# One expert block's second matrix in four transfers, and a moved wait on GpSimd, in a fused attention and mixture-of-experts kernel

### What does this kernel compute?

```python
def _moe2_ref(x, w_skip, w_gate, w1, w2):          # x: 2304 x 512
    out = x.copy()
    do_compute = x @ w_skip > 0
    xc = x[do_compute]
    logits = xc @ w_gate                            # 8 experts
    e_idx = np.argmax(logits, axis=1)
    probs = softmax(logits); gate_w = probs[np.arange(len(xc)), e_idx]
    for e in range(8):
        mask = e_idx == e
        h = np.maximum(xc[mask] @ w1[e], 0.0)       # w1[e]: 512 x 1024
        y[mask] = gate_w[mask, None] * (h @ w2[e])  # w2[e]: 1024 x 512
    out[do_compute] = xc + y
    return out
```

### What was edited?

The load of w2 for block 2 is issued as four transfers of a quarter each, with a semaphore for each; ScalarE waits for each quarter before it rounds it. In block 2 alone, ScalarE makes the first half of `hT_hi` ahead of the fourth part, and VectorE makes the first half of `hT_lo` behind the second part of the rest. On GpSimd the wait for a chunk's scatters is moved from the tick `j == 7` of the next chunk to the tick `j == 1` of the one after it; in the last chunk both are waited for, at `j == 1` and `j == 7`.

```diff
--- before.py
+++ after.py
@@ -262,7 +262,7 @@
         econst0 = sem("econst0")
         w1_in = [sem("w1_in0"), sem("w1_in1")]
         w2_in = [sem("w2_in0"), sem("w2_in1")]
-        w2t_in = sem("w2t_in")
+        w2t_in = [sem(f"w2t_in{k}") for k in range(4)]
         w2hi_ok = sem("w2hi_ok")
         w2lo_ok = sem("w2lo_ok")
         hThi_ok = [sem("hThi0_ok"), sem("hThi1_ok")]
@@ -340,7 +340,7 @@
         def w2_there(eng, b, bh, slot_):
 
             if third(b):
-                eng.wait_ge(w2t_in, 16)
+                eng.wait_ge(w2t_in[0], 16)
             elif slot_ % 2 == 0 and not (isinstance(b, int) and b == 0):
                 eng.wait_ge(w2_in[0], loaded(bh, slot_) - 16)
             else:
@@ -458,7 +458,10 @@
 
             def load_w2t(e):
                 e2 = w2_dram[bass.ds(e, 1), :, :].rearrange("o (f p) n -> p (o f) n", p=P)
-                sp.dma_start(w2t[:, :].rearrange("p (f n) -> p f n", f=EFB), e2).then_inc(w2t_in, 16)
+                to = w2t[:, :].rearrange("p (f n) -> p f n", f=EFB)
+                for k in range(4):
+                    f = slice(2 * k, 2 * k + 2)
+                    sp.dma_start(to[:, f, :], e2[:, f, :]).then_inc(w2t_in[k], 16)
 
             def load_block(b, bh, slot_):
                 e = sp.value_load(eid_i[0:1, bass.ds(b, 1)], min_val=0, max_val=NE - 1)
@@ -912,6 +915,8 @@
             def split_w2(b, bh, slot_, k):
 
                 par = slot_ % 2
+                if k > 0 and third(b):
+                    act.wait_ge(w2t_in[k], 16)
                 if k == 0:
                     w2_there(act, b, bh, slot_)
                     if isinstance(b, int) and b == 0:
@@ -1032,10 +1037,18 @@
             nblk = act.value_load(cbi_i[0:1, NV - 1:NV], min_val=NE, max_val=NBLK)
 
             def expert_block(b, bh, slot_):
-                for k in range(4):
-                    split_w2(b, bh, slot_, k)
-                for half in range(2):
-                    expert_relu(b, half)
+                if third(b):
+                    split_w2(b, bh, slot_, 0)
+                    split_w2(b, bh, slot_, 1)
+                    split_w2(b, bh, slot_, 2)
+                    expert_relu(b, 0)
+                    split_w2(b, bh, slot_, 3)
+                    expert_relu(b, 1)
+                else:
+                    for k in range(4):
+                        split_w2(b, bh, slot_, k)
+                    for half in range(2):
+                        expert_relu(b, half)
                 rows_T_out(b + 1, slot_ + 1)
 
             blocks(act, nblk, expert_block)
@@ -1478,10 +1491,18 @@
             nblk = dve.value_load(cbi_i[0:1, NV - 1:NV], min_val=NE, max_val=NBLK)
 
             def expert_block(b, bh, slot_):
-                for k in range(4):
-                    rest_of_w2(b, slot_, k)
-                for half in range(2):
-                    rest_of_relu(b, half)
+                if third(b):
+                    rest_of_w2(b, slot_, 0)
+                    rest_of_w2(b, slot_, 1)
+                    rest_of_relu(b, 0)
+                    rest_of_w2(b, slot_, 2)
+                    rest_of_w2(b, slot_, 3)
+                    rest_of_relu(b, 1)
+                else:
+                    for k in range(4):
+                        rest_of_w2(b, slot_, k)
+                    for half in range(2):
+                        rest_of_relu(b, half)
                 gate_rows(b, bh, slot_)
 
             blocks(dve, nblk, expert_block)
@@ -1604,7 +1625,9 @@
                 g_lo_out(J)
                 if c > 0 and j == 6:
                     scatter_tokens(c - 1)
-                if c > 0 and j == 7:
+                if c > 1 and j == 1:
+                    all_placed(c - 2)
+                if c == NC - 1 and j == 7:
                     all_placed(c - 1)
                 if c == 1 and j == 1:
                     nc.gpsimd.memset(blank[:, :, :], 0.0).then_inc(blank_ok, 1)
```

### What does the profiler show before the change?

The page is one execution under the profiler, slowest core; times in us unless marked ns, Lnnn a source line. Parts: engine busy times, 40 slices in busy tenths (PEclk is TensorE's granted clock), DMA queues, the critical chain, the costliest instruction groups (busy, mean ns, idle before and its releaser), DMA issues. The chain is left out here.

```text
span 711.5 us, 13645 instructions
## 1 busy us (share of the span) xinstructions
PE 682.2 (96%) x4958; PEld 604.0 (85%) x4958; DVE 488.1 (69%) x940; ACT 357.4 (50%) x784; POOL 254.2 (36%) x231
## 2 busy tenths in 40 slices
PE   6898999999999999999999999999999979999995
PEld 5776898879898989888989888987988969899894
DVE  5797767867776885785786686679589545455352
ACT  5555566555554565456545555453554053443350
POOL 4312342443352343353344344335553331221221
PEclk9899999999999999999999999999999999999998
DMA  9734131151244132125115114102647799999940
GB/s 275 236 101 141 46 98 38 38 98 44 69 91 104 50 78 82 39 63 109 38 38 134 39 37 99 38 1 60 237 140 262 228 392 354 346 345 357 342 176 2
DMA packets 62835, 97.16 MB, mean 137 GB/s; under 512 B 23015, under 2 KB 27111, under 8 KB 62769
## 3 DMA queue, kind: packets, MB, share of 16 engines
q1 hardware_dynamic: 59152, 91.01, 42.0%
q0 software_dynamic: 3168, 4.51, 2.1%
q10 hardware_dynamic: 448, 0.79, 0.4%
HBM read 84.97 MB, written 13.73 MB: 139 GB/s over the span
## 5 line engine op out<-in xcount | busy, mean ns | idle before, releaser
L1552 POOL TENSOR_TENSOR q_sb<-n_sb,r_sb 128x512 f32<-128x512 f32 x72 | 94.3, 1309 | 287.1 <-DVE a_sb L1141 163.0
L628 PE MATMUL Y<-wout_hi,g_hi 128*128 128x512 f32 x272 | 111.6, 410 | 3.2 <-ACT g_hi L885 3.0
L609 PE MATMUL H<-x_hi,win_hi 128*128 128x256 f32 x384 | 112.4, 293 | 2.0 <-DVE x_lo L1075 1.9
L609 PE MATMUL H<-x_hi,win_lo 128*128 128x256 f32 x384 | 108.9, 284 | 0.0
L609 PE MATMUL H<-x_lo,win_hi 128*128 128x256 f32 x384 | 108.8, 283 | 0.0
L628 PE MATMUL Y<-wout_lo,g_hi 128*128 128x512 f32 x272 | 107.3, 395 | 0.0
L1558 POOL TENSOR_TENSOR g_lo<-g_sb,g_hi 128x512 fp32r<-128x512 f32 x68 | 88.2, 1297 | 2.5 <-ACT g_hi L885 1.9
L721 PEld LDWEIGHTS H<-xT,w 128*128 128x128 f32 x768 | 87.6, 192 | 1.0
L721 PE MATMUL H<-xT,w 128*128 128x128 f32 x768 | 88.0, 275 | 0.0
L1121 DVE TENSOR_SCALAR u_sb<-e_sb 128x512 f32<-128x512 f32 x72 | 34.0, 472 | 73.8 <-ACT e_sb L870 73.0
L885 ACT CAST g_hi<-g_sb 128x512 fp32r<-128x512 f32 x68 | 42.2, 620 | 74.6 <-DVE g_sb L1154 72.4
(11 more groups left out here) (205 smaller groups left out, 1408.0 us busy)
## 6 DMA issues: line engine op xcount, KB each, us to landing
w<-moe_w SPq DMA_DIRECT2D x23, 2048.0 KB, 10.9
kT<-k_T SPq DMA_DIRECT2D x32, 256.0 KB, 3.0
vw<-v_w SPq DMA_DIRECT2D x32, 256.0 KB, 3.0
y_rows<-ytile SPq DMA_DIRECT2D x36, 128.2 KB
out_rows<-ytile SPq DMA_DIRECT2D x36, 128.0 KB
win<-moe_w_in SPq DMA_DIRECT2D x8, 512.0 KB, 8.5
qbd<-q_T SPq DMA_DIRECT2D x64, 64.0 KB, 2.6
wout<-moe_w_out SPq DMA_DIRECT2D x8, 512.0 KB, 7.9
```

Source lines behind the costliest of these rows:

```text
L609: last = nc.tensor.matmul(HM3[J % 3][:, f, :], wt[:, j, d, f * P:(f + 1) * P], xt[:, c % 2, d, :], start=(n == 0), stop=(n == 3 * DB - 1))
L628: last = nc.tensor.matmul(Y[t][:, :], gt[:, J % 2, lo:lo + P], wt[:, 2 * j + f, :], start=(j == 0 and f == 0 and wt is wout_hi and gt is g ...
L1552: nc.gpsimd.tensor_tensor(q_sb[:, :], n_sb[:, J % 2, :], r_sb[:, J % 2, :], ALU.mult).then_inc(q_ok, 1)
```

### What were the times without the change?

| | before |
|---|---|
| median of 3 runs | 712.65 us (710.62 to 714.82) |
| the profiled execution | 713.13 us, span 711.5 us |
| TensorE matmul busy | 682.2 us, 96% of the span |
| VectorE / ScalarE / GpSimd busy | 69% / 50% / 36% |
| TensorE busy from 160 to 480 us | 320.00 of 320.00 us |
| TensorE busy, granted clock, 570 to 580 us | 6.08 of 10.00 us, 0.83 |
| DMA busy share, rate, 580 to 640 us | 1.00, 352 GB/s |
| one part of the rest of w2 (VectorE) / one half of hT_lo | 1.22 us / 0.68 us |
| issue of the w2t load, its landing | 559.44 us, 570.2 us |

### What happened to the run time?

The edit saved 0.72% of the run time.

The changed kernel took 706.52 us, median of 5 runs (704.98 to 708.16), against 712.44 us for the kernel before (5 runs, 709.43 to 714.82): a ratio of 0.9928 with a 95% interval of 0.9904 to 0.9952, or 5.1 us less by that ratio (the two medians are 5.9 us apart). Measured again beside each other on another chip, the ratio was 0.9916 (0.9894 to 0.9938). The forecast was 709.0 us in a range of 705.8 to 711.8, with 706.2 us named for the case that the DMA queues had room. The profiled execution took 705.03 us with a span of 703.4 us.

The account below looks back on a forecast made before the run. TensorE, busy 96% of the span, was taken to set the end, with full DMA engines limiting gains from 570 to 680 us. Sum: 712.65 - 1.3 (GpSimd's wait) - 2.3 (block 2) = 709.0 us, range 705.8 to 711.8.

Parts of the forecast that it names:

- the case that the DMA queues had room: Blocks behind block 2: if the DMA queues had room, the full 6.5 us would stay, for 706.2 us.
- GpSimd's wait: Second chunk: GpSimd sits 6.0 us waiting for placed tokens, g_lo reaches TensorE 1.3 us late; all 1.3 us gained and kept.
- Block 2 locally: Block 2: quarters landing one behind the other remove TensorE's 3.92 us wait for hT_lo and about 1.3 us of lower clock.
- What is kept of it: Blocks after block 2: of 5.2 us gained there, 2.3 us stay to the end, as landings hold TensorE back.
- the slack of the tightest block: Late blocks: operands ready at 669.0 where TensorE wants them at 670.43, 1.4 us; in the last block 2.8 us.
- The time from a landing to the operands: After each w2 landing: 1.1 us rounding, four VectorE parts of 1.2 us, 0.7 us of hT_lo, together put at 6.5 us.
- The two premises: From 570 to 680 us: DMA engines are full, and landings stay where they are, 13.2 us apart.
- The way to a slower kernel: Three added issues and smaller transfers delay the weight stream some 2 us; new wait at block 3, about 715 us; slower 0.05.

### Why was the prediction right in kind and too small in size?

The kernel got faster by 5.1 us by the ratio of 0.9928 (the medians are 712.44 and 706.52 us), inside the forecast range and further than the 3.6 us forecast. The main cause: the stall of TensorE at block 2, 3.9 us of waiting for hT_lo (the rest of the ReLU output, an operand of the down matmuls) and 1.6 us of lower clock behind it, is gone, and most of that stays to the end. With the block 2 part alone the kernel took 707.36 us against 711.6, 4.1 us less; with GpSimd's wait alone 710.4 us.

**GpSimd's wait, forecast 1.3 us: right.** The prediction read the 1.3 us for which TensorE waited for g_lo as the whole price of GpSimd's wait for its scatters. Moving the wait alone gave a ratio of 0.9980 (1.4 us), and on another chip 0.9960 (2.8 us, with an interval from 1.4). The chunk in which the wait sat needs 56.7 us with it moved and 57.3 to 58.3 us in five profiles with it in the old place. The gain was carried on: from the second store of rows (204.84 us before, 202.38 after) to the first w1 load behind 540 us both kernels need 338.9 us.

**Block 2 locally, forecast 5.2 us (3.9 of waiting, 1.3 of lower clock): right.** From the end of the up matmuls to the end of the down matmuls block 2 took 11.36 us before and 5.85 after, 5.5 us less. The part at the lower clock is read from the matmuls behind the wait:

```profile
577.25 0.63 PE L739 MATMUL OB<-w2t_lo,hT_hi 128*128 128x512 f32 x1
577.68 0.63 PE L739 MATMUL OB<-w_hi,hT_lo 128*128 128x512 f32 x1
...
579.74 0.39 PE L739 MATMUL OB<-w2t_lo,hT_hi 128*128 128x512 f32 x1
579.97 0.40 PE L739 MATMUL OB<-w_hi,hT_lo 128*128 128x512 f32 x1
```

They start 0.43 us apart at 1.2 GHz and 0.23 us apart at 2.4 GHz. The Trainium skill, "TensorE: Matmul & The Clock Gate", section "Wait — 56ns, not 53.3ns?", gives 426.7 ns and 215.7 ns from start to start for 512 columns at the two levels; the first agrees with this trace, the second is a little under it.

**What is kept of it, forecast 2.3 of 5.2 us: this term was mis-sized.** With the block 2 part alone the kernel gained 4.1 us, with an interval of 2.8 to 5.5. The prediction said that the DMA engines are full from 570 to 680 us and that the landings of the weights stay where they are, so that TensorE could come forward only by the slack of the tightest block, 1.4 to 2.8 us. The time from a landing to the operands was taken as 6.5 us, though its terms add up to 6.6; the trace has 6.5 us from w2's landing to TensorE's start at block 2. The two premises, full engines and landings that stay, rested on a DMA busy share of 1.00 beside about 350 GB/s, and on landings 13.2 us apart. Neither showed a limit. With two thirds of the down matmuls left out of blocks 4 to 11, the landings followed each other every 11.3 us, at 395 GB/s. The loads had been keeping TensorE's pace, since each is issued when TensorE lets go of a buffer. In the changed kernel TensorE let go of the buffers earlier, the loads ran at 390 to 400 GB/s from 570 to 610 us, and the landings came forward with it: the w2 of block 4 landed at 590.12 instead of 595.19 us, that of block 5 at 601.89 instead of 608.44. The Trainium skill, "DMA: Bandwidth & Descriptors", section "Where 436 GB/s comes from", puts the limit for transfers from HBM at about 358 GB/s, the share of one core where two share a stack; 393 to 397 GB/s over 20 us windows here, on one core, are above that. By that figure the queues would have been full as predicted, and the measurement decides against it. The prediction had named this case, queues with room, and priced it at 706.2 us; the measured 706.52 us is near that, in part by luck, since the local gain was a little larger than the 5.2 us in that sum and some of it was given back.

**What of the idea holds.** There is such a limit, but at 395 GB/s, and in the changed kernel it is reached only in blocks 3 to 5, right behind the late start of the stream. Of the 5.5 us, 0 to 1.9 us are given back there: in a second profile of the changed kernel the down matmuls of block 3 took 7.76 us instead of 5.9, with a wait of 1.2 us for hT_lo behind a w2 that landed late, while the first had no such wait; with the four transfers alone 1.3 us were given back, 0.7 us of them waiting for gathered rows. Such losses, unequal from execution to execution, can account for the step from the 5.5 us of the trace to the 4.1 us of the times; that they do wasn't shown. And TensorE could not come much further in the profile that tests it: with 7.4 us of its matmuls taken out of blocks 3 and 4, the profiled kernel reached the end of block 5 only 0.2 us earlier (45.2 against 45.4 us from the end of block 2's up matmuls), with 4.5 us of waits for hT_lo and for gathered rows and a lower clock in their place.

**The way to a slower kernel** that the prediction named, the weight stream delayed by smaller transfers and a new wait at block 3, was seen in part: the wait at block 3 exists, but it cost at most 1.9 us against 5.5 us gained. Smaller transfers did not slow the stream: with w2 of blocks 3 and 4 in quarters too, it ran at 397 and 399 GB/s from 570 to 590 us.

**What within the block 2 part does it.** In the traces either half was nearly enough. Four transfers in the old order left no wait at block 2 (ratio 0.9959). The last quarter landed 10.3 us behind the first issue, hardly sooner than one transfer of 2 MB does (10.8 to 11.8 us), but three of the four roundings and part of VectorE's work were done by then, so that hT_lo was ready 3.1 us behind the last landing (566.25 to 569.38 us) instead of 6.3 (570.23 to 576.5). One transfer in the new order left 0.2 us of wait in its profile (ratio 0.9966), in which the load had been issued 2.6 us earlier relative to the end of the up matmuls than in the kernel before, so the new order alone is shown only with that lead. It is not the load behind w2t that makes it late: with that load held back, w2t still landed 11.4 us after its issue, and TensorE waited 4.1 us.

Open is why the kernel before took 717.98 us on one chip; there the kernel with GpSimd's wait moved and the next w1 load held back took 713.41 us although its profile still had a stall of 4.1 us.

### What carries over to other kernels?

A DMA share of 1.00 doesn't show that the queues are at their limit; look at who issues the loads, and compare the GB/s with the highest that any stretch of the same trace reaches (in the profile before 404 from 530 to 540 us and 397 from 570 to 580 us, against 352 from 580 to 640 us). When buffers are released by the engine that waits, the landings keep that engine's pace and come forward with it, until the backlog from a late start is what counts. To close a stall behind one large load, cut the load so that work on its parts can begin earlier, or reorder what depends on it; here either alone left 0.2 us of wait or none in its profile, so the second of the two had little to add there. Leaving out a wait that kept large transfers behind a small gather cost 3.9 us here, most of what the change had gained.

### What did the runs show of the hardware that was not expected?

- One transfer of 2 MB landed 11.4 us after its issue with no other matrix load in flight, 184 GB/s. The four transfers of 512 KB had their first quarter on the chip 5.6 us after the first issue and the last about 10.3 us after it (555.96, 561.55 and 566.25 us).
- With the wait ahead of w2t's load left out and the transfers issued at 552.51 us, the kernel lost 3.9 us, and in its profile rows came 3.0 us late at 587 us, 35 us later. How the one leads to the other stays open. A scatter of 128 rows took 7.75 us beside the stream, a gather 7.53.
- The time up to the first chunk's store varied from 91.8 to 97.3 us over fourteen profiles of kernels that are the same there. That is more than the whole change, so the traces of two single executions are compared here by stretches and not by their spans. From that store to the end of the span the kernel before takes 616.6 and 617.4 us in its two profiles, the changed kernel 609.4 and 611.5.
